# Attention: the product with V by halves of a unit, the last keys as zero-padded full blocks, the engines' order by pairs of tiles

**Profile.** One profiled execution on the slowest core, in us unless ns is written; L12 is line 12 of the kernel. 1 busy time (PEld: TensorE's weight loads), 2 busy tenths in 40 slices (PEclk: granted clock), 3 DMA queues, 4 the chain that ended last, 5 costly groups with the idle time before them and its releaser, 6 DMA issues. The chain is left out here.

```text
span 870.2 us, 15313 instructions
## 1 busy us (share of the span) xinstructions
PE 823.3 (95%) x6076; PEld 655.6 (75%) x6076; DVE 470.2 (54%) x919; ACT 336.4 (39%) x654; POOL 146.8 (17%) x76
## 2 busy tenths in 40 slices
PE   7998999999999999999999999999999999996766
PEld 1224888888888887889899999999999999963224
DVE  6886666666666677577643444444443453344113
ACT  5887555565555666443211111111121121143213
POOL 0610455334543344010010010010010000000000
PEclk9999999999999999999999999999999999997987
DMA  5997816323414520051010010010000026850998
GB/s 165 374 321 250 335 71 193 120 92 118 146 74 135 197 51 15 2 182 37 1 37 1 0 37 1 1 37 1 1 1 0 1 68 225 285 196 1 337 354 299
DMA packets 55871, 103.61 MB, mean 119 GB/s; under 512 B 6584, under 2 KB 22840, under 8 KB 53752
## 3 DMA queue, kind: packets, MB, share of 16 engines
q1 hardware_dynamic: 55800, 102.63, 35.9%
HBM read 87.21 MB, written 15.41 MB: 118 GB/s over the span
## 5 line engine op out<-in xcount | busy, mean ns | idle before, releaser
L910 ACT ACTIVATE g_hi<-g 128x384 fp32r<-128x384 f32 x96 | 50.4, 525 | 299.1 <-DVE g L874 299.1
L870 DVE TENSOR_SCALAR neg<-h,alpha 128x384 f32<-128x384 f32 x96 | 59.3, 617 | 194.1 <-PE h L835 188.8
L713 DVE CUSTOM_DVE_ANT_0 prob<-scores,bias 128x576 f32<-128x576 f32 x128 | 96.6, 756 | 95.5 <-PE scores L646 88.2
L835 PE MATMUL h<-x_hi,w_in_hi 128*128 128x384 f32 x384 | 129.7, 338 | 0.0
L835 PE MATMUL h<-x_hi,w_in_lo 128*128 128x384 f32 x384 | 129.1, 336 | 0.0
L835 PE MATMUL h<-x_lo,w_in_hi 128*128 128x384 f32 x384 | 129.0, 336 | 0.0
L750 ACT ACTIVATE prob<-prob,nmax 128x576 f32<-128x576 f32 x128 | 99.0, 773 | 61.7 <-DVE nmax L713 57.0
L850 PE MATMUL y<-w_out_hi,g_hi 128*128 128x512 f32 x288 | 112.5, 390 | 2.0 <-DVE g_lo L880 2.0
L850 PE MATMUL y<-w_out_lo,g_hi 128*128 128x512 f32 x288 | 112.2, 390 | 0.0
L850 PE MATMUL y<-w_out_hi,g_lo 128*128 128x512 f32 x288 | 112.2, 389 | 0.0
L646 PE MATMUL scores<-k_hi,q_st 128*128 128x288 f32 x336 | 104.3, 329 | 1.2 <-ACT out_sb L463 0.8
(11 more groups left out here) (139 smaller groups left out, 1196.3 us busy)
## 6 DMA issues: line engine op xcount, KB each, us to landing
expert_weights<-moe_w_dram SPq DMA_DIRECT2D x24, 1024.0 KB, 8.7
qk_raw<-qk_dram SPq DMA_DIRECT2D x16, 1184.0 KB, 6.0
bias_rows<-out_sb SPq DMA_DIRECT2D x40, 256.0 KB, 4.6
expert_weights<-moe_w_dram SPq DMA_DIRECT2D x16, 512.0 KB, 9.1
x_buf<-table_dram SPq DMA_DIRECT2D x20, 256.0 KB, 4.6
bias<-bias_rows SPq DMA_DIRECT2D x16, 288.0 KB, 2.9
v<-v_dram SPq DMA_DIRECT2D x16, 288.0 KB, 2.8
x_raw<-inverses SPq DMA_DIRECT2D x12, 384.0 KB, 5.1
```

Of the source, the lines that this page charges most:

```text
L713: dve.tensor_tensor_reduce(out=self.prob_of(s).rearrange("p (a b) -> p a b", a=2), in0=self.scores[n % 2][:, :, 0:HALF], in1=ak.bias[:, s] ...
L835: last = pe.matmul(self.h[n % 3][:, 0:MLP_CHUNK], weights.in_tile(part, f, kt), x[:, kt, :], start=kt == 0 and x is keep.x_hi and part is ...
L870: dve.tensor_scalar(self.neg[n % 2][:], bank, 0.0, keep.alpha[:, f:f + 1], ALU.min, ALU.mult).then_inc(self.neg_made, 1)
L910: act.activation(self.g_hi[n % 3][:], self.g[n % 2][:], ACT.Copy).then_inc(self.g_hi_made, 1)
```

**Starting point.**

| what | us |
|---|---|
| median of 3 runs (lowest, highest) | 874.17 (872.21, 876.62) |
| the profiled execution's own time | 872.0 |
| its span | 870.2 |
| PE busy in the span | 823.3 (95%) |
| DVE, ACT, POOL busy | 470.2, 336.4, 146.8 |
| mean granted TensorE clock | 0.984 |

**Task.**

```
scores = q @ k.T / 8 + bias[head]          # 576 x 576 for each batch and head
attn = exp(scores - rowmax); attn /= attn.sum(-1) + 1e-9
x = attn @ v                               # 576 x 64
```

**Patch.** V gets ten blocks instead of nine: the last 64 keys of each head now have a block of their own with zeros in the rows of the other head, so that its matmul uses all 128 rows. `weigh` is called by half: half 0 is pairs 0 and 1 (256 columns), half 1 is pairs 2 and 3 and the tail tile (320 columns). Each half is issued in two portions, key blocks 0 and 1, and blocks 2, 3 and 4. `pt` and `fifth` hold a half each; those of half 0 lie where the bias table and later quarters 0 and 1 of the second weights lie, so quarter 0 is now loaded with the other quarters after attention. The order of every engine is written by pairs p of unit u. ScalarE and VectorE take the same tiles as before.

```diff
-V_BLOCKS = 2 * K_TILES + 1
+V_BLOCKS = 2 * K_TILES + 2
+HALVES = 2
+HALF_COLS = (2 * P, 2 * P + TAIL)
...
+    def pt_free(self, u, s):
+
+        return HALVES * (u - 1) + self.half(s) + 1
...
+        when(eng, self.weighed, self.pt_free(u, s))
+        if s == TAIL_TILE:
+            place, source = (self.pt[1][:, :, :, 2 * P:2 * P + TAIL].rearrange("p x k c -> p k x c"),
+                             bank[:].rearrange("p k (x c) -> p k x c", x=2))
+        else:
+            at = P * (s // 2 % 2)
+            place, source = self.pt[self.half(s)][:, s % 2, :, at:at + P], bank[:]
+        copy(place, source).then_inc(self.taken[n % 2], 1)
...
-                sp.wait_ge(self.weighed, self.groups_before(u, 0))
+                sp.wait_ge(self.weighed, HALVES * u)
                 sp.dma_start(ak.v[(u + 1) % 2][:], d.v[u + 1]).then_inc(ak.v_in[(u + 1) % 2], 16)
             if u == 0:
                 for q in range(QUARTERS):
                     weights.load_in(sp, d.w_in, q)
-                weights.load_out(sp, d.w_out, 0)
...
+        def weigh(u, half, blocks):
+            v, count = ak.v[u % 2], HALF_COLS[half]
+            last_tile = TAIL_TILE if half else TAIL_TILE // 2 - 1
+            if blocks[0] == 0:
                 pe.wait_ge(ak.v_in[u % 2], 16 * (u // 2 + 1))
-                when(pe, keep.x_evac, 2 * u)
-            if p == 2:
-                pe.wait_ge(keep.x_evac, 2 * u + 1)
-            if p < PAIRS:
-                self.taken_wait(pe, n - 1)
-            self.taken_wait(pe, n)
-            pe.wait_ge(self.fifth_taken, self.groups_before(u, p) + 1)
-            cols = slice(2 * P, 2 * P + TAIL) if p == PAIRS else slice(P * (p % 2), P * (p % 2 + 1))
-            for kt in range(K_TILES):
+                when(pe, keep.x_evac, HALVES * u + half)
+                for s in (last_tile - 1, last_tile):
+                    self.taken_wait(pe, TILES * u + s)
+            else:
+                pe.wait_ge(self.fifth_taken, self.group(u, last_tile) + 1)
+            for kt in blocks:
                 for x in range(2):
-                    moving = self.pt_tail[:, kt, TAIL * x:TAIL * (x + 1)] if p == PAIRS else self.pt[p % 2][:, x, kt, :]
-                    pe.matmul(self.sums[TAIL * x:TAIL * (x + 1), cols], v[:, K_TILES * x + kt, :], moving,
-                              start=kt == 0, stop=False)
-            for x in range(2):
-                own = slice(TAIL * x, TAIL * (x + 1))
-                moving = self.fifth_tail[own, own] if p == PAIRS else self.fifth[p % 2][own, :]
-                last = pe.matmul(self.sums[own, cols], v[own, 2 * K_TILES, :], moving, start=False, stop=True)
-            last.then_inc(self.weighed, 1)
-
-        if n == 0:
+                    block = 2 * K_TILES + x if kt == K_TILES else K_TILES * x + kt
+                    moving = self.fifth[half][:] if kt == K_TILES else self.pt[half][:, x, kt, :]
+                    last = pe.matmul(self.sums[TAIL * x:TAIL * (x + 1), 0:count], v[:, block, :], moving,
+                                     start=kt == 0, stop=kt == K_TILES)
+            if blocks[-1] == K_TILES:
+                last.then_inc(self.weighed, 1)
+
+        if u == 0 and p == 0:
             pe.wait_ge(keep.consts_in, 32)
-        if 0 <= n - WEIGH < ALL_TILES and ((n - WEIGH) % TILES % 2 == 1 or (n - WEIGH) % TILES == TAIL_TILE):
-            weigh(n - WEIGH)
-        if n < ALL_TILES:
-            score(n)
-        if 0 <= n - TURN < ALL_TILES:
-            turn(n - TURN)
+        if u < UNITS:
+            score(2 * p)
+            score(2 * p + 1)
+        if p == 0 and u > 0:
+            turn(u - 1, 6)
+            turn(u - 1, 7)
+            turn_fifth(u - 1, 7)
+            weigh(u - 1, 0, (2, 3, 4))
+            turn(u - 1, TAIL_TILE)
+            turn_fifth(u - 1, TAIL_TILE)
+        if p > 0 and u < UNITS:
+            turn(u, 2 * p - 2)
+            turn(u, 2 * p - 1)
+            turn_fifth(u, 2 * p - 1)
+        if p == 1 and u > 0:
+            weigh(u - 1, 1, (0, 1))
+        if p == 2 and u > 0:
+            weigh(u - 1, 1, (2, 3, 4))
+        if p == 3 and u < UNITS:
+            weigh(u, 0, (0, 1))
+            score(TAIL_TILE)
...
+            for x in range(2):
+                own = slice(TAIL * x, TAIL * (x + 1))
+                last = dve.tensor_copy(place[own, 2 * P:2 * P + TAIL], self.fifth_bank[own, own])
+            last.then_inc(self.fifth_taken, 1)
...
+        if u < UNITS:
+            negate(2 * p)
+            negate(2 * p + 1)
+        if p == 0 and u > 0:
+            take(u - 1, 6)
+            take(u - 1, 7)
+            take_fifth(u - 1, 7)
+            take(u - 1, TAIL_TILE)
+            take_fifth(u - 1, TAIL_TILE)
+        if p > 0 and u < UNITS:
+            take(u, 2 * p - 2)
+            take(u, 2 * p - 1)
+            take_fifth(u, 2 * p - 1)
+        if p == 3 and u < UNITS:
+            negate(TAIL_TILE)
...
+        if p == 0 and u > 0:
+            exponent(u - 1, TAIL_TILE)
+        if p == 1 and u > 0:
+            take(u - 1, TAIL_TILE)
+            take_sums(u - 1, 0)
+        if p == 3 and u > 0:
+            take_sums(u - 1, 1)
+        if u < UNITS:
+            exponent(u, 2 * p)
+        if p == 0 and u > 0:
+            take(u - 1, 6)
+            take(u - 1, 7)
+        if p > 0 and u < UNITS:
+            take(u, 2 * p - 2)
+            take(u, 2 * p - 1)
+        if u < UNITS:
+            exponent(u, 2 * p + 1)
...
-        for q in range(1, QUARTERS):
+        for q in range(QUARTERS):
             weights.load_out(sp, d.w_out, q)
...
-            vt[hp, :, TAIL * x:TAIL * (x + 1), 2 * K_TILES] = v[:, head, 4 * P:]
+            vt[hp, :, TAIL * x:TAIL * (x + 1), 2 * K_TILES + x] = v[:, head, 4 * P:]
...
+                for u in range(UNITS + 1):
+                    for p in range(PAIRS):
+                        if u == UNITS and p == 0:
+                            pe.wait_ge(attention.maxed, ALL_TILES)
+                        if u == UNITS and p < mlp.EARLY:
+                            mlp.hidden(pe, keep, weights, 0, p)
+                        attention.tensor_step(pe, keep, ak, u, p)
...
+                        if (u, p) in ((13, 2), (14, 2)):
+                            weights.low_in(dve, u - 13)
+                        if (u, p) == (15, 2):
+                            low_x(dve, keep, 0)
...
+                        if (u, p) in ((13, 1), (14, 1)):
+                            weights.high_in(act, u - 13)
+                        if (u, p) == (15, 1):
+                            high_x(act, keep, 0)
```

More of the change, by code:

```diff
@@ L537, in place @@
         self.nmax = sb("nmax", [P, NMAX_RING])
[L538 to L541, removed]
+        self.pt.append(sb("pt1", [P, 2, K_TILES, HALF_COLS[1]]))
+        self.fifth.append(sb("fifth1", [P, HALF_COLS[1]]))
         self.scores = [ps(f"scores{k}", [P, 2, 512]) for k in range(2)]
@@ L648, in score, with turn @@
             last.then_inc(self.scored, 1)
-        def turn(n):
-            u, s = divmod(n, TILES)
+        def turn(u, s):
+            n = TILES * u + s
             pe.wait_ge(self.exped, n + 1)
@@ L660, in turn, with turn_fifth @@
             last.then_inc(self.turned, 1)
[L661 to L668, removed]
+        def turn_fifth(u, s):
+            when(pe, self.fifth_taken, self.group(u, s))
+            if s < TAIL_TILE:
@@ L697, in tensor_step @@
-        if n == 0:
-            pe.wait_ge(keep.consts_in, 32)
-        if 0 <= n - WEIGH < ALL_TILES and ((n - WEIGH) % TILES % 2 == 1 or (n - WEIGH) % TILES == TAIL_TILE):
-            weigh(n - WEIGH)
-        if n < ALL_TILES:
-            score(n)
-        if 0 <= n - TURN < ALL_TILES:
-            turn(n - TURN)
[L706 to L709, removed]
+                return
@@ L710, in negate, with vector_step @@
+        if p == 1 and u > 0:
[5 more added lines that the diff above has]
+            score(TAIL_TILE)
+    def vector_step(self, dve, keep, ak, u, p):
+        def negate(s):
+            n = TILES * u + s
+            if u % BATCH == 0 and s % 2 == 0:
                 dve.wait_ge(ak.bias_in[s // 2], (32 if s == TAIL_TILE else 48) * (u // BATCH + 1))
             dve.wait_ge(self.scored, n + 1)
-            when(dve, self.fifth_turned, self.last_use(u, s))
+            when(dve, self.fifth_turned, self.prob_free(u, s))
@@ L716, in negate, with take @@
                                      accum_out=self.nmax[:, n % NMAX_RING:n % NMAX_RING + 1]).then_inc(self.maxed, 1)
[L718 to L724, removed]
+        def take(u, s):
+            if (TILES * u + s) % 2 == 1:
+                self.take(dve, dve.tensor_copy, u, s)
@@ L725, in take_fifth @@
+        def take_fifth(u, s):
+            place = self.fifth[self.half(s)]
+            dve.wait_ge(self.fifth_turned, self.group(u, s) + 1)
+            if s < TAIL_TILE:
+                when(dve, self.weighed, self.pt_free(u, s))
+                at = P * (s // 2 % 2)
```

(51 more changed lines are left out.)

66 lines of the change are left out of this document (22 added, 44 removed).

**After the run.** New time over old: 0.9878, so faster.

The changed kernel takes 864.38 us (862.13 to 864.61, 3 runs) where the kernel before takes 874.17: ratio 0.9878, 95% interval 0.9831 to 0.9926. Run again in the first set of the experiments it took 864.47 (861.85 to 867.25, 6 runs) against 874.36, ratio 0.9885 (0.9864 to 0.9905). The forecast was 861, range 852 to 870.

What follows compares the result with a forecast made beforehand. TensorE's issue was taken to bound attention. The profiled 872.0 us, less 15.7 gained through attention's end, plus 2.6 for the clock, gave 858.9; the median's 2.2 above that gave 861, range 852 to 870.

Steps and rivals of the forecast that it cites:

- What bounds attention: Attention: TensorE's issue sets the pace, with a unit taking 18.16 us before the change.
- The product: Product with V in each unit: TensorE's work falls from 7.39 to 5.98 us.
- width: Product with V: wider matmuls drop a fixed part of 0.014 us for 30 pairs of instructions, 0.42 us a unit.
- The unit: Attention, one unit after the change: 16.07 us of work plus waits of 0.47 and 0.14, 16.7; bounds 16.07 and 17.2.
- the tail's `negate`: Second tile's scores of the next unit: TensorE waits for the bank this frees, 0.47 us a unit.
- turn 3: Step 2 of a unit: TensorE waits 0 to 0.3 us for the exponent, 0.14 taken on average.
- the distance of the median from the profiled execution: Whole kernel: the median of the runs lies 2.2 us above the profiled execution.
- The end of attention: Last unit to first output: the late quarter 0 load makes a 2.04 us wait 9.7; gain shrinks from 24.4 to 15.7.
- The clock: Idle before the first output: the clock falls to half speed, costing 0 to 5.1 us, 2.6 taken.
- The price of an instruction: Product with V: the skill's 60 cycles per matmul, taken as additive, gives 1.5 us a unit; the forecast kept 0.42.
- Long streams: Rival, product with V: the two heads' long streams no longer run side by side; 939 us, chance 0.05.
- VectorE and ScalarE: Rival, attention: their waits grow, 0.5 us a unit more giving 869 us, 1.0 giving 877; chance 0.13.

Runs made afterwards that it cites:

- narrow: Changed kernel with the width taken back: each half of the product in pieces of 128, 128 and 64 columns, order and padding kept; 867.15 us.
- padded_only: Kernel before with the zero-padded blocks for the last keys alone, its order, widths and early load kept; 859.89 us, ratio 0.984.
- all_three: Changed kernel with tail_first, q0_early and hidden_after together; 844.33 us, ratio 0.9668.
- filler: Changed kernel with 50 unused matmuls of 384 columns behind the last product, in TensorE's idle; 862.44 us, ratio 0.9871.
- after_again: Changed kernel run again with no edit; 864.47 us.
- tail_first: Changed kernel with the tail tile's scores moved ahead of the first portion of the product in step 3; 854.74 us, ratio 0.9775.
- hidden_after: Changed kernel with each of the three early hidden groups behind its attention step instead of ahead of it; 858.55 us, ratio 0.9836.
- q0_early: Changed kernel with quarter 0 of the second weights loaded once half 0 of the last unit is weighed; 859.95 us, ratio 0.9835.

**Why the prediction was right.**

*What bounds attention.* Right: padding took 0.15 us out of each of five products and 0.75 off the unit; taking TensorE's one regular wait away took 0.62.

*The product.* The sum was nearly right and its parts were not. Pairs of instructions of 256 and 320 columns cost 0.216 and 0.269, what I extrapolated. A portion costs 0.05 more than I gave it: eight instructions of 256 and four of the fifth take 191.32 to 192.76, 1.44, against 0.218 x 6 + 0.09 = 1.40. But I gave width 0.42 us a unit; it is 0.11 (narrow, 17.09 to 16.98). Padding is worth 0.75 (padded_only), about 0.15 for each of the five changes to 64 rows, against 5 x 0.13 in my rows. What is left, 17.41 to 17.09, 0.32, came with order and halves together; no run takes them apart.

*The unit, 16.7 against 16.98: the term that was mis-sized.* The waits were sized well: the tail's `negate` was foreseen at 0.47 and is 0.44 on average, turn 3 was foreseen at 0.14 and is 0.2 in every second unit (1.07 instead of 0.87 for eight transposes). What I left out are 0.05 us for the first pair of instructions of each of the four portions, 0.2 a unit, and the 0.11 by which scores start slower behind a wait. Together 0.3; over 15 units the period's miss is 4.2 us.

*Where the miss was hidden.* The profiled execution was forecast at 858.9 and took 864.6, 5.7 more: 4.1 by the first output (364.92 against 360.8), 2.2 in the experts, which I had not priced, less 0.6 of the clock. Of that the median shows only 3.4. I had added 2.2, the distance of the median from the profiled execution in the kernel before; in the changed kernel the median lies 0.2 below it. That these two offset each other is luck.

*The end of attention.* Right in each step: last `negate` to last product 13.9 (I had 13.5), from there to the first output 9.4 (9.7). I saw that the wait grows but not how cheaply it could be had back: the place of quarter 0 is free two portions, 8.3 us, ahead of the last product's end.

*The clock.* Foreseen at 2.6, measured at 2.0; it fell 3.5 us into the idle, and 4.4 us of output ran at half speed where I had 5.3. The place of the fall was a guess (behind idles of 9.4 to 9.9 us the traces have 3.7 to 6.1 us of output at half speed), so that it came near is luck in part. The Trainium skill, TensorE: Matmul & The Clock Gate, the section on HAM oscillation, has the work behind a long wait for a DMA start cold; the traces agree, with a first output of 0.80 us for 0.49.

*The price of an instruction and of a change of form.* The Trainium skill, TensorEngine Tiling (Array Packing), Instruction Overhead, has about 60 cycles for each matmul; taken as additive that does not hold here: 60 instructions more a unit cost 0.11 us, under 2 ns each. Key Properties in the Trainium skill, TensorEngine Tiling (Array Packing), say that a change of tiling mode drains TensorE; the 0.15 us of each 64-row group agree with that, though the traces show the time and not the draining.

*The rivals.* Long streams still run side by side: 320 columns of both heads take 0.269 us, and the rival needed 0.04 more. VectorE and ScalarE did not take over, not even at 16.36 us a unit. The waits came to 0.54 a unit, where I had 0.61 and that rival 0.5 more.

Of the change's own gain, most came from the smallest edit. Padding gives 0.75 us a unit, 11.3 in 15 units. Order, halves and width add 1.18 - 0.75 = 0.43 a unit, some 6 us, and the end of attention takes 8.9 back, 2.0 more through the clock. By these numbers the change without the padding would have lost some 4 us (an estimate; it was not run).

**What to carry to other kernels.**

When an edit removes instructions, ask which changes of form go with them: here the two matmuls of 64 rows (four instructions) cost 0.15 us more than full rows of zeros, and making one wide matmul of two or three gave nearly nothing. A buffer that is put into the place of an early load takes that load's cover away: issue the load when the buffer's last reader is through, not at the stage's end. And put useful work, the third hidden group here, into the wait that is left. Alone it left 7.4 us of idle and the clock fell; together with the earlier load it left 2.0, and the clock held.

**What the runs showed of the hardware.**

The experts are the same code in all kernels, and took 101.7 to 105.7 us in the ten traces. In nine of them the time goes with the granted clock: 101.7, 101.8 and 102.6 us with 25.4 to 25.5 us at half speed in them, 104.2 and 104.9 with 31 to 33, 105.5 to 105.7 with 36 to 40. Only the kernel before stands aside (103.5 with 27.6). Why one kernel's experts meet more of the lower clock than another's is not shown. Two of the traces, the whole experts each (changed kernel, padded_only):

```profile
757.20:862.80 105.60, 81.47 (x610) 39.83 (x608) 35.07 (x70) 30.30 (x64) 0.00 (x0) 0.81 0.67 228
```

```profile
754.20:856.00 101.80, 76.11 (x610) 37.26 (x608) 34.69 (x70) 29.97 (x64) 0.00 (x0) 0.87 0.71 239
```

So 4 us of a kernel of 860 can come from its end without any edit to it, nearly as much as this change's load costs; a difference of that size is better read from the stage that was edited.

In six traces TensorE stood idle for 4.3 to 9.9 us ahead of the first output, and in all six the clock fell, 3.3 to 5.4 us after the idle began. With an idle of 2.0 or 2.1 us (the kernel before, padded_only, all_three), or filled (filler), it did not fall. How much of the output then ran at half speed does not follow from the length of the idle: 4.4, 3.7, 4.0 and 6.1 us behind idles of 9.4, 9.8, 9.9 and 9.5 (changed kernel, after_again, narrow, tail_first), 4.1 behind 7.4 (hidden_after), 5.95 behind 4.3 (q0_early). The output of tail_first:

```profile
355.70:361.70 6.00, 6.00 (x16) 5.13 (x17) 3.72 (x5) 2.42 (x3) 0.00 (x0) 0.50 1.07 325
```

So shortening the idle from 9.4 to 4.3 us gained the waiting and nothing of the clock; with 2.0 us there was nothing to pay. Lengths between these two were not run.
